# A linear-attention and two-mixture kernel: Sinkhorn spread over two chunks, six input slots, own term on ScalarE

### What does this kernel compute?

```python
batch, n_heads, seq, head_dim = (4, 8, 768, 48)      # attention
for t in range(S):
    cur = np.einsum('bhd,bhe->bhde', u[None] * kt, vt)
    y[:, :, t] = np.einsum('bhd,bhde->bhe', rt, state + cur)
    state = w[None, :, :, None] * state + np.einsum('bhd,bhe->bhde', kt, vt)

N, D, E, F = (3072, 384, 8, 1024)                    # mixture 1
logits = x @ w_gate      # tokens assigned greedily by logit, N // E per expert
for e in range(E):
    out[mask] = np.maximum(x[mask] @ w1[e], 0.0) @ w2[e]

logits = x @ w_gate                                  # mixture 2
P = np.exp(logits - logits.max())
for _ in range(8):
    P /= P.sum(1, keepdims=True) + 1e-09
    P /= P.sum(0, keepdims=True) + 1e-09
    P *= N / E
for e in range(E):
    out += P[:, e:e + 1] * (np.maximum(x @ w1[e], 0.0) @ w2[e])
```

### What was edited?

In attention there are six slots in place of four; GpSimd works one tile further ahead; the multiplication of v with the own sums moves from one VectorE operation to eight ScalarE ones; the decay tables come in four pieces, and the scores of the first tiles no longer wait for the gates. The two mixtures become one block with the experts of mixture 1 unrolled. The logits of mixture 2 come out in token order, so that their transposes go. The Sinkhorn rounds are cut into steps at set places of chunks 0 and 1; the rows of chunk 0 are copied unweighted by ScalarE and weighted later; with expert 0 the sums are written and not added, and the memset of `x_rows` goes.

```diff
-    SLOTS = 4
+    SLOTS = 6
...
                         load_tile(2)
-                        load_tile(3)
                         sp.dma_start(gate1[:], moe_w_gate).then_inc(gates_loaded, 16)
                         sp.dma_start(gate2[:], moe2_w_gate).then_inc(gates_loaded, 16)
+                        for t in range(3, SLOTS):
+                            load_tile(t)
...
                         pool.wait_ge(decay_ready, 1)
                         scale_r(0)
+                        scale_r(1)
+                        pool.wait_ge(tables_ready, 1)
+                        keys(0)
                         pool.wait_ge(u_loaded, 16)
-                        pool.wait_ge(tables_ready, 1)
+                        own_products(0)
                         for t in range(T):
-                            if t % C < C - 1:
-                                keys(t)
+                            if (t + 1) % C < C - 1 and t < T - 1:
+                                keys(t + 1)
+                            if t < T - 2:
+                                scale_r(t + 2)
                             if t < T - 1:
-                                scale_r(t + 1)
-                            own_products(t)
+                                own_products(t + 1)
...
-                        dve.wait_ge(const_ready, CONSTS)
+                        dve.wait_ge(const_ready, 1)
...
-                            nc.vector.tensor_reduce(own_sum[:], rku[:, t % 2], AX.X, ALU.add).then_inc(own_summed, 1)
-                            dve.wait_ge(own_summed, t + 1)
-                            nc.vector.tensor_tensor(own[:, t % 2], rows_in[:, t % SLOTS, 2].rearrange("p (h d) -> p h d", h=H),
-                                                    own_sum[:].unsqueeze(2).to_broadcast([P, H, D]), ALU.mult).then_inc(own_scaled, 1)
+                            need(dve, own_scaled, t - 1)
+                            nc.vector.tensor_reduce(own_sum[:, t % 2], rku[:, t % 2], AX.X, ALU.add).then_inc(own_summed, 1)
...
-                        pe.wait_ge(gates_loaded, 32)
-                        pe.wait_ge(tables_ready, 1)
                         for t in range(T):
                             scores_of(t)
+                            if t == 2:
+                                pe.wait_ge(tables_ready, 1)
+                                pe.wait_ge(gates_loaded, 32)
...
+                        def own_rows(t):
+                            act.wait_ge(own_summed, t + 1)
+                            act.wait_ge(rows_loaded[t % SLOTS], loads(t))
+                            need(act, x_ready, t - 1)
+                            for h in range(H):
+                                last = nc.scalar.activation(own[:, t % 2, h], rows_in[:, t % SLOTS, 2, h * D:(h + 1) * D], ACT.Copy,
+                                                            scale=own_sum[:, t % 2, h:h + 1])
+                            last.then_inc(own_scaled, 1)
...
+            COLUMN_SUMS = {("hidden", 0, 6): 0, ("out", 0, 7): 1, ("out", 0, 16): 2, ("out", 0, 25): 3,
+                           ("hidden", 1, 2): 4, ("hidden", 1, 5): 5, ("out", 1, 4): 6, ("out", 1, 14): 7}
+            STEPS = {(0, 3): ["rows0"], (0, 4): ["parts0"], (0, 6): ["cols0"], (0, 7): ["rows1"],
+                     (0, FT): ["parts1", "cols1", "rows2", "parts2", "cols2", "rows3", "parts3", "cols3", "chunk", "rows4", "parts4"],
+                     (1, 2): ["cols4"], (1, 3): ["rows5"], (1, 4): ["parts5"], (1, 5): ["cols5"], (1, 6): ["rows6"], (1, 7): ["parts6"],
+                     (1, FT): ["chunk", "cols6", "rows7", "parts7", "cols7"]}
...
+                    def gate_products(e):
+                        pe.wait_ge(y_now, DT * e + DT)
+                        need(pe, logit2_kept, e)
+                        for j in range(CT):
+                            for d in range(DT):
+                                last = nc.tensor.matmul(logits2_ps[:, j * E:(j + 1) * E],
+                                                        x2T[:, d, CAP * e + j * P:CAP * e + (j + 1) * P], gate2[:, d],
+                                                        start=(d == 0), stop=(d == DT - 1), skip_group_check=True)
...
+                    def column_sums(n):
+                        pe.wait_ge(cols_ready, n + 1)
+                        if early_sum(n) and n > 0:
+                            pe.wait_ge(rows_copied, QT)
+                        nc.tensor.matmul(column_bank(n), ones_f[:], col_part[:], start=True, stop=True, skip_group_check=True)\
+                            .then_inc(cols_summed, 1)
...
+                        if opening(i) and i == 0:
+                            for j in range(QT):
+                                act.wait_ge(rows_ready, j + 1)
+                                nc.scalar.activation(sums[:, j], out_ps[j][:, 0:DM], ACT.Copy).then_inc(rows_copied, 1)
+                        if opening(i) and i == 1:
+                            act.wait_ge(weight_done, 1)
+                            act.wait_ge(rows_copied, QT)
+                            for j in range(QT):
+                                nc.scalar.activation(sums[:, j], sums[:, j], ACT.Copy, scale=weight[:, 0, j:j + 1]).then_inc(rows_weighted, 1)
```

More of the change, by code:

```diff
@@ L172, in attention_moe_kernel @@
                 rku = sb(ctx, "rku", [P, 2, H, D])
-                own_sum = sb(ctx, "own_sum", [P, H])
+                own_sum = sb(ctx, "own_sum", [P, 2, H])
                 own = sb(ctx, "own", [P, 2, H, D])
@@ L187, in attention_moe_kernel @@
                 decay_ready = sem(ctx, "decay_ready")
+                growth_ready, growth_out_ready = sem(ctx, "growth_ready"), sem(ctx, "growth_out_ready")
                 table_turned = sem(ctx, "table_turned")
@@ L238, in _ @@
                     def _(pool):
+                        nc.gpsimd.memset(ones_f[:], 1.0).then_inc(const_ready, 1)
                         nc.gpsimd.memset(ident[:], 0.0).then_inc(const_ready, 1)
-                        nc.gpsimd.memset(ones_f[:], 1.0).then_inc(const_ready, 1)
                         nc.gpsimd.memset(ones_bf[:], 1.0).then_inc(const_ready, 1)
@@ L306, in _ @@
                         nc.vector.tensor_tensor(pw[:, 7], decay[:, :, P], pw[:, 5], ALU.mult).then_inc(decay_ready, 1)
-                        chain.link(nc.vector.reciprocal(growth[:], decay[:, :, 1:P + 1]))
+                        for q in range(HP):
+                            nc.vector.reciprocal(growth[:, q], decay[:, q, 1:P + 1]).then_inc(growth_ready, 1)
                         def scale_k(t):
@@ L311, in scale_k @@
                             nc.vector.tensor_tensor(rkT[:, t % SLOTS, 1], rkT[:, t % SLOTS, 1], growth[:], ALU.mult).then_inc(k_scaled, 1)
-                        dve.wait_ge(decay_ready, 1)
-                        nc.vector.tensor_tensor(growth_out[:], growth[:], pw[:, 7, :].unsqueeze(2).to_broadcast([P, HP, P]),
-                                                ALU.mult).then_inc(decay_ready, 1)
+                        dve.wait_ge(growth_ready, HP)
                         scale_k(0)
+                        dve.wait_ge(const_ready, CONSTS)
                         dve.wait_ge(table_turned, 1)
@@ L424, in _ @@
                         pe.wait_ge(const_ready, CONSTS)
-                        pe.wait_ge(decay_ready, 2)
                         for q in range(HP):
+                            pe.wait_ge(growth_out_ready, q + 1)
                             last = nc.tensor.transpose(table_ps[:, q * P:(q + 1) * P], growth_out[:, q], ident[:])
                         last.then_inc(table_turned, 1)
-                        pe.wait_ge(gates_loaded, 32)
-                        pe.wait_ge(tables_ready, 1)
                         for t in range(T):
                             scores_of(t)
+                            if t == 2:
+                                pe.wait_ge(tables_ready, 1)
+                                pe.wait_ge(gates_loaded, 32)
                             if t % C < C - 1:
@@ L461, in turned_x @@
                             nc.scalar.activation(xT[:, t % 2].rearrange("p t n -> p (t n)"), xT_ps, ACT.Copy).then_inc(xT_ready, 1)
+                        def own_rows(t):
[6 more added lines that the diff above has]
+                            last.then_inc(own_scaled, 1)
                         act.wait_ge(decay_ready, 1)
+                        for q in range(HP):
+                            act.wait_ge(growth_ready, q + 1)
+                            nc.scalar.activation(growth_out[:, q], growth[:, q], ACT.Copy, scale=pw[:, 7, q:q + 1])\
+                                .then_inc(growth_out_ready, 1)
                         for t in range(T):
@@ L468, in _ @@
                                 turned_x(t - 2)
+                            own_rows(t)
                         turned_x(T - 2)
@@ L873, in attention_moe_kernel @@
             x2T = sb(late, "x2T", [P, DT, N])
+            x_in = sb(late, "x_in", [P, CT, DM])
```

(135 more changed lines are left out.)

436 lines of the change are left out of this document (265 added, 171 removed).

### Where does the old version spend its time?

The page is one execution under the profiler, slowest core; times in us unless marked ns, Lnnn a source line. Parts: engine busy times, 40 slices in busy tenths (PEclk is TensorE's granted clock), DMA queues, the critical chain, the costliest instruction groups (busy, mean ns, idle before and its releaser), DMA issues.

```text
span 2248.7 us, 30933 instructions
## 1 busy us (share of the span) xinstructions
PE 2082.9 (93%) x12123; PEld 1888.5 (84%) x12123; DVE 802.4 (36%) x1487; ACT 470.1 (21%) x678; POOL 404.5 (18%) x251
## 2 busy tenths in 40 slices
PE   7994334999989999999999999999999999999998
PEld 6994324999879899889889889889889889989988
DVE  6567774222262322322322322322322322322322
ACT  1111000444321221212212211311221221112111
POOL 6553113555410020002001100200010020003111
PEclk9776555999999999999999999999999999999999
DMA  5652000233300000001000000100010010000000
GB/s 194 227 180 79 0 0 21 106 133 133 113 28 0 0 32 25 0 0 56 0 0 28 28 0 0 56 0 0 0 56 0 0 56 0 0 0 14 18 24 28
DMA packets 18659, 91.93 MB, mean 41 GB/s; under 512 B 2880, under 2 KB 6080, under 8 KB 14528
## 3 DMA queue, kind: packets, MB, share of 16 engines
q1 hardware_dynamic: 15552, 82.02, 10.0%
q0 software_dynamic: 3072, 9.44, 1.2%
HBM read 82.01 MB, written 9.44 MB: 41 GB/s over the span
## 4 chain that ended last, share of the span: by engine, by line
PE 72%; DVE 1%; issue 0%; POOL 0%; DVEq 0%
PE bank L923 72%; DVE weight L1255 0%; PE bank L895 0%; PE bank L1138 0%; DVE row_sum L1241 0%; DVE x_lo L916 0%; PE bank L907 0%; DVE weight L1244 0%; DVE col_part L1246 0%; POOL out_dram L1230 0%; DVE row_sum L1243 0%; DVE col_inv L1251 0%; DVE col_inv L1254 0%; DVE x_rows L1285 0%; DVE row_sum L1242 0%
## 5 line engine op out<-in xcount | busy, mean ns | idle before, releaser
L923 PE MATMUL bank<-x_hi,w_hi 128*128 128x512 f32 (+1 forms) x1344 | 524.0, 390 | 1.9 <-ACT x_hi L1002 1.2
L923 PE MATMUL bank<-x_hi,w_lo 128*128 128x512 f32 (+1 forms) x1344 | 523.7, 390 | 0.0
L923 PE MATMUL bank<-x_lo,w_hi 128*128 128x512 f32 (+1 forms) x1344 | 520.4, 387 | 0.0
L923 PE MATMUL bank<-w_hi,h_hi 128*128 128x384 f32 x1536 | 519.3, 338 | 0.0
L923 PE MATMUL bank<-w_lo,h_hi 128*128 128x384 f32 x1536 | 518.9, 338 | 0.0
L923 PE MATMUL bank<-w_hi,h_lo 128*128 128x384 f32 x1536 | 518.8, 338 | 0.0
L1202 ACT ACTIVATE h_hi<-bank 128x512 fp32r<-128x512 f32 x384 | 229.3, 598 | 1190.2 <-PE bank L923 1190.2
L1261 DVE SCALAR_TENSOR_TENSOR h_lo<-bank,h_hi 128x512 fp32r<-128x512 f32 x384 | 265.5, 692 | 557.8 <-ACT h_hi L1202 557.8
L145 POOL TENSOR_TENSOR w_lo<-w_raw,w_hi 128x3072 fp32r<-128x3072 f32 x16 | 109.3, 6830 | 1310.9 <-ACT w_hi L137 1310.9
L1285 DVE SCALAR_TENSOR_TENSOR x_rows<-bank,weight,x_rows 128x384 f32 (+1 forms) x192 | 118.4, 618 | 529.5 <-PE bank L923 529.4
L923 PEld LDWEIGHTS bank<-x_hi,w_lo 128*128 128x128 f32 x1344 | 254.0, 189 | 53.6
(11 more groups left out here) (177 smaller groups left out, 1454.1 us busy)
## 6 DMA issues: line engine op xcount, KB each, us to landing
w_raw<-moe_w_dram SPq DMA_DIRECT2D x32, 1536.0 KB, 6.2
rows_in<-rkv_rows_dram SPq DMA_DIRECT2D x24, 576.0 KB, 4.8
rkT<-rk_turned_dram SPq DMA_DIRECT2D x24, 512.0 KB, 3.5
x_dram<-x_rows SPq DMA_DIRECT2D x24, 192.0 KB, 4.8
x_in<-x_dram,home POOLq DMA_INDIRECT x24, 3.7
out_dram<-x_rows,home POOLq DMA_INDIRECT x24, 2.6
u_tok<-u_rows_dram SPq DMA_DIRECT2D x1, 192.0 KB, 4.8
gate<-moe_w_gate_dram SPq DMA_DIRECT2D x2, 12.0 KB, 9.6
```

Of the source, the lines that this page charges most:

```text
L923: done = nc.tensor.matmul(out_tile, a, b, start=first and n == 0, stop=last and n == len(terms) - 1, skip_group_check=True)
```

### How long did it take before?

| what | before |
|---|---|
| median of three runs | 2233.24 us |
| profiled execution, time | 2250.78 us |
| profiled execution, span | 2248.7 us |
| mean granted TensorE clock | 0.94 |
| busy PE, PEld, DVE, ACT, POOL | 2082.9, 1888.5, 802.4, 470.1, 404.5 us |
| attention | 0 to about 187 us |
| assigning tokens | about 187 to 370 us |
| mixture 1 | about 370 to 612 us |
| mixture 2 | about 612 to 2249 us |

### What did the forecast say?

TensorE was taken to bound both changed stretches, with its idle and low-clock time to be gained: 22 (clock) + 6 (gaps, start) + 12 (mixtures) - 4 (profile above median) = 36 us, giving 2197 us, range 2170 to 2218 us.

### What happened to the run time?

The edit saved 1.3% of the run time.

The changed kernel takes 2203.12 us (median of four runs, 2200.14 to 2204.88), the kernel before beside it 2231.34 us (2226.75 to 2238.69). The ratio is 0.9869, 95% interval 0.9839 to 0.9899: 28 us, or 1.3%, faster.

What follows compares the result with a forecast made beforehand.

Steps and rivals of the forecast that it cites:

- four slots issue a load too late: Attention: GpSimd waited 58.3 us for tile loads, opening TensorE gaps; six slots and GpSimd a tile further ahead lengthen the lead.
- The clock's share: Attention: half-clock TensorE work costs about 33 us, of which two thirds, 22 us, was expected back.
- 6 us of gaps and start: Attention: 6 us expected back from TensorE's gaps, some 4 us, and the 3.6 us wait for the gates.
- the 3.6 us of the gates: Start of attention: TensorE's wait for the gates, 3.6 us, was expected to go.
- took off 4 us: Whole kernel: profiled execution 17 us above the median, so the median probably holds fewer low-clock stretches; 4 us less gain.
- The sum of the terms: Whole kernel: 22 us of clock, 6 us of gaps and start and 12 us of mixtures, before the 4 us deduction.
- 12 us for them: Start of mixture 2: spreading the Sinkhorn rounds hides most idle and low-clock time, and 24 transposes go: 12 us.
- eight small operations a tile fit there: Attention: the own-term product moves to ScalarE, busy only 8 to 13 us in each 50, so eight operations fit.
- a way to a slower kernel: Attention: ScalarE's late own term keeps TensorE at half clock; some 25 us net, 2258 us; chance of over 0.5% slower 0.03.
- Unrolled experts cost code only: Mixtures: unrolling the experts was said to cost code only, with no time term in the sum.

### Why was the prediction right?

The prediction said 2197 us, within 2170 to 2218 us, and faster with a chance of 0.93. Measured were 2203.12 us against 2231.34 us. The mechanism was right; the size came out near in part because two errors of opposite sign met.

**The main cause is that the tile loads are no longer late, and that TensorE so keeps its full clock in most of attention.** The prediction said that four slots issue a load too late, that the gaps come from there, and that the clock falls behind them. With six slots, and the gates loaded one tile earlier, as the only edit the kernel took 2216.05 us against 2238.33 us beside it, and its attention ended at 153.3 us, against 187.0 us in the trace before and 152.3 us in the trace after; TensorE's granted clock was 1.00 from 50 to 150 us where it had been 0.76 and 0.73. With every other part of the change but four slots the kernel took 2230.1 us, against 2203.12 us with six. The two were timed beside different runs of the kernel before; against those they are 0.5% and 1.3% faster. By time alone the slots do not stand out: the mixture change alone took 2214.0 us, 1.1% faster than the kernel before beside it, and the slots alone are 0.9% faster. That attention has the larger part rests on the traces, 34.7 us of 45.6, and on the kernel with four slots. GpSimd's waits for tiles were 58.3 us before, 1.1 us with six slots alone and 45.2 us with all but the slots. By the Trainium skill (TensorE: Matmul & The Clock Gate, "HAM oscillation — how this bites in real kernels"), a wait for a DMA between bursts of matmuls sends the engine back to its low clock and the next burst starts cold; the trace of the kernel with the mixtures alone changed agrees, with 24 us at a mean clock of 0.55 behind a gap of 3.3 us at the weight loads. Other falls came behind gaps of half a microsecond or none; they stay open, below.

**The clock's share was put too low, and the baseline too high.** The prediction took two thirds of 33 us back, 22 us, and 6 us of gaps and start, 28 us for attention; the traces have 34.7 us. Its 33 us came from rows that begin at 50 us, but the traces already part before: from 8 to 50 us TensorE issued 381 matmuls after and 279 before, which at some 10 a microsecond (506 in 50 us at full clock, with six slots alone) is 10 us, an estimate. Of this 5.8 us are the earlier first scores, of which the prediction had the 3.6 us of the gates; the rest is mainly that TensorE reached its full clock by 14.6 us and not at about 31 us. Of the later falls not all went: the kernel after has two, of 3 us and 10 us.

The prediction took off 4 us because the profiled execution lay 17 us over the median. That is the term that was mis-sized: the traces differ by 45.6 us and the medians by 28.2 us, so 17 us of the trace's difference were never in the median. It left 24 us for attention; the measured 28.2 us less the 10.5 to 11.9 us that the traces give the mixtures leave some 17, an estimate. An execution with the attention code of before, profiled with the mixtures changed, ended attention at 170.7 us and not at 187.0 us: one long fall of the clock where the other had three. The sum of the terms, 40 us, was 5.6 us short of the traces; the correction was 13 us short; together the gain was put at 36 us in place of 28, and the one error hid part of the other. A wait of the profiled run has to be priced for the median run.

**The mixtures: the size was right, the reading was not.** The prediction gave 12 us for them: 7.2 us of waits for column sums, the clock behind them, and the 24 transposes. From mixture 1 to the end the traces have 10.5 us, and with the mixture change alone 11.9 us. That the sum was so near is luck in part: the longest of those waits, 4.6 us, was not the column sums' own, and a wait of 3.4 us took its place. Timeline of VectorE in the kernel before, and of GpSimd beside it (start us, us, engine, line):

```profile
626.33 0.20 DVE L1254 RECIPROCAL col_inv<-col_inv 128x8 f32<-128x8 f32 x1
626.56 6.43 DVE L1255 TENSOR_TENSOR weight<-weight,col_inv 128x192 f32<-128x192 f32 x1
633.02 0.62 DVE L1241 TENSOR_REDUCE row_sum<-weight 128x24 f32<-128x192 f32 x1
```

```profile
626.00 6.77 POOL L149 TENSOR_TENSOR w_lo<-w_raw,w_hi 128x3072 fp32r<-128x3072 f32 x1 [7.05 <-issue]
```

VectorE's product with `col_inv`, 0.36 us otherwise, took 6.43 us and ended within 0.3 us of GpSimd's subtraction for w2; the column sum that TensorE waited for comes behind it. TensorE needs that subtraction too. With the column sums spread out, it waits for it directly: the 3.4 us of the kernel after, which every kernel with the mixture change shows, at 3.0 to 3.4 us. Behind that gap the clock still falls; windows of the kernel after:

```profile
592.00:594.00 2.00, 0.02 (x1) 0.00 (x0) 2.00 (x1) 1.95 (x2) 2.00 (x1) 1.00 0.00 0
594.00:596.00 2.00, 0.59 (x3) 0.59 (x4) 1.97 (x2) 0.02 (x1) 1.36 (x1) 1.00 0.00 0
596.00:598.00 2.00, 2.00 (x10) 2.00 (x9) 1.86 (x6) 0.00 (x0) 0.00 (x0) 0.67 0.93 233
598.00:600.00 2.00, 2.00 (x8) 2.00 (x8) 0.16 (x1) 0.00 (x0) 0.00 (x0) 0.50 0.98 418
```

What was gained is the gap of 2.3 us at the end of the first chunk, with the clock at 0.50 from 660 to 666 us behind it, the rest of the first one, and the transposes, 1.8 us of work and 1.6 us of wait.

**The own term on ScalarE.** The prediction said that eight small operations a tile fit there; as a way to a slower kernel it named that they might end late in each tile, at 25 us. They take 1.91 us a tile and do not hold the own term up; they hold up the copy of the turned tile, which stands in line with them, so that TensorE waited three times by half a microsecond. With the own term back on VectorE attention ended at 148.4 us in the trace in place of 152.3 us, and the kernel took 2202.1 us, no measurable difference. So the rest of the attention change brings little: six slots and the mixture change without it took 2205.53 us, 2.4 us more, inside the spread.

**Unrolled experts cost code only**, said the prediction. No trace shows a new wait of TensorE in mixture 1; the unrolling was not tried by itself.

What stays open is what decides a fall. In the trace with the attention change alone the clock was 0.50 from about 120 to 147 us with all tiles there, behind a gap of half a microsecond. The kernel after has such gaps near 51, 84 and 118 us; the clock stayed at 1.00 behind the first two and fell for some 3 us behind the third. Near 142.7 us it fell again, for the last 10 us of attention, with no such gap ahead; with six slots and the mixture change it did so near 143.6 us. When TensorE first reaches its full clock varies too: with four slots between about 31 and 38 us in three traces, with six by 14.6 to 20.9 us in four traces and at about 31 us in one. So late tiles cause the long gaps, and long gaps are followed by falls; not every fall has such a cause, and how often the changed kernel has one was not counted.

### What carries over to other kernels?

Where a tuned stage shows TensorE busy and its clock well under full, look for what arrives late just before each fall; here a gap of 3.3 us cost some 11 us behind it. Not every fall has such a gap. Count lead in tiles against the longest thing that can stand in the same queue, here 3 MB of weights, not against the load's own few microseconds. Begin the count at the first matmul, not where the profile first lists a lower clock. And before summing waits of one profiled execution, set its time beside the median: what it has above it is not there to be gained.

### What did the runs show of the hardware?

A VectorE operation with two inputs in SBUF can be held for as long as a GpSimd operation runs. The product of `weight` with `col_inv`, 128x192, takes 0.36 us alone; beside GpSimd's 128x3072 subtraction it took 6.43 us before and 4.18 us after. Shorter holds run through attention: VectorE's product with `growth`, 128x512 with two inputs in SBUF, took 0.68 us at its shortest and 1.42 us at the median of its 24 in the kernel after, while GpSimd was busy 102 of the 144 us from 8 us on. Timeline of VectorE in the kernel after, then of GpSimd:

```profile
590.36 0.69 DVE L1226 SCALAR_TENSOR_TENSOR h_lo<-bank,h_hi 128x512 fp32r<-128x512 f32 x1 [1.41 <-ACT h_hi L1128]
590.97 0.15 DVE L1199 TENSOR_SCALAR col_inv<-bank 128x8 f32<-128x8 f32 x1
591.16 0.20 DVE L1202 RECIPROCAL col_inv<-col_inv 128x8 f32<-128x8 f32 x1
591.40 4.18 DVE L1203 TENSOR_TENSOR weight<-weight,col_inv 128x192 f32<-128x192 f32 x1
595.61 0.69 DVE L1226 SCALAR_TENSOR_TENSOR h_lo<-bank,h_hi 128x512 fp32r<-128x512 f32 x1
```

```profile
580.95 0.38 POOL L1290 PARTITION_ALL_REDUCE top_all<-top  x1 [12.56 <-DVE top L1231]
588.63 6.73 POOL L149 TENSOR_TENSOR w_lo<-w_raw,w_hi 128x3072 fp32r<-128x3072 f32 x1 [7.30 <-issue]
```

The held operation ends at 595.58 us, GpSimd's at 595.36. The operations ahead of it, with an input in PSUM or with one input, ran at their usual length beside GpSimd. The Trainium skill (GPSIMD Engine Reference, its table of specifications) says that GpSimd's SBUF interfaces are shared with VectorE, with contention for instructions with two SBUF inputs; the trace agrees: the small operation here ended only once the large one had.

The last rows also show 7.30 us between the reduction over partitions and the subtraction that follows it on GpSimd, with nothing waited for (7.05 us before). The reduction is listed at 0.38 us, but its successor started 7.68 us after it. Started 7.3 us earlier the subtraction would have ended near 588 us, before TensorE came to wait for it at 592 us; that is argued from the trace, and moving the one behind the other was not tried.

The granted clock is not to be read before its first change. In the kernel before it is listed as 1.00 from 0 to 50 us, but the first sixteen score matmuls, at 15.7 us, span 2.08 us, as they do at 51.8 us at a listed 0.50 (1.2 GHz); at 46.3 us, at 1.00 (2.4 GHz), they span 1.16 us. Timeline of TensorE, a line of the kernel before and one of the kernel after:

```profile
27.21 2.08 PE L377 MATMUL bank<-rkT 64*128 64x128 f32 x16
14.61 1.16 PE L381 MATMUL bank<-rkT 64*128 64x128 f32 x16 [1.04 <-DVE rkT L318]
```

TensorE worked at the lower level until about 31 us before, and only until some time ahead of 14.6 us after, whatever the row says.
